# Attention inside a fused f32 kernel: the first key tile's two probability parts stacked in one product

### Which function is being tuned?

```python
# q, k, v: (4, 8, 576, 64) f32; f: (4, 8, 576)
scores = (q @ k.T) / sqrt(64) + cum[:, None] - cum[None, :]   # cum = cumsum(log f)
scores = where(causal, -1e9, scores)
attn = softmax(scores)
x = (attn @ v) -> (2304, 512)
x = (sigmoid(x @ w_gate) * (x @ w_val)) @ w_out               # 512 -> 1536 -> 512
out = elu(x @ w2_in) @ w2_out                                 # 512 -> 2048 -> 512
```

### What was edited?

The remainder of key tile 0 goes to rows 64 to 127 of the rounded part's place, in place of zeros' turned image, by a VectorE instruction of its own; the instruction for the other key tiles starts at tile 1. The 64 values of key tile 0 are loaded twice, to rows 0 to 63 and 64 to 127. One product over 128 rows then sums both parts. Two products of a head fall away: one of 512 columns, one of 64. The turns of 64-row tiles take 64 rows and an identity of 64 columns, so two memsets at the start go.

```diff
+        def first_keys(t):
+            q0, n = (0, 192) if t == 1 else (START[t], P)
+            return pt[0:REST, q0:q0 + n], pt[REST:P, q0:q0 + n], flat[0:REST, t_at(t):t_at(t) + n]
...
-                sp.dma_start(rawv[0:REST, slot, 0, :], v_d[h, 0:REST, :]).then_inc(s_rawv[slot], 16)
+                for a in range(2):
+                    sp.dma_start(rawv[a * REST:(a + 1) * REST, slot, 0, :], v_d[h, 0:REST, :]
+                                 ).then_inc(s_rawv[slot], 16)
...
-            nc.vector.memset(raw[REST:P, :, 4, :, :], 0.0).then_inc(s_zero, 1)
-            nc.vector.memset(rawv[REST:P, :, 0, :], 0.0).then_inc(s_zero, 1)
...
-                cut_lo(dst, src, pt_blocks(0, t)[0]).then_inc(s_ptlo, 1)
+                cut_lo(dst[:, 1:], src[:, 1:], pt_blocks(0, t)[0][:, 1:]).then_inc(s_ptlo, 1)
+                hi_part, lo_part, src = first_keys(t)
+                cut_lo(lo_part, src, hi_part).then_inc(s_ptlo, 1)
...
-                    last = nc.tensor.transpose(flat[:, Q_AT + c * P:Q_AT + (c + 1) * P], both, ident[:, :])
+                    last = nc.tensor.transpose(flat[:, Q_AT + c * P:Q_AT + c * P + n], both, ident[0:n, 0:n])
...
-                    nc.tensor.transpose(flat[:, t_at(1):t_at(1) + P], probs[:, h % 2, 0:P], ident[:, :])
+                    nc.tensor.transpose(flat[:, t_at(1):t_at(1) + REST], probs[0:REST, h % 2, 0:P],
+                                        ident[0:REST, 0:REST])
...
-                for a in range(2):
-                    nc.tensor.matmul(o, vs[:, 0, :], turned_probs(a, 0, 0, 64), start=a == 0, stop=a == 1)
+                nc.tensor.matmul(o, vs[:, 0, :], turned_probs(0, 0, 0, 64), start=True, stop=True)
                 for kt in range(QT):
...
-                    for a in range(2):
+                    for a in range(2 if kt > 0 else 1):
```

More of the change, by code:

```diff
@@ L740, in cut_v @@
                     return
-                pool.wait_ge(s_rawv[h % 3], 32 * (h // 3) + 32)
+                pool.wait_ge(s_rawv[h % 3], 48 * (h // 3) + 48)
                 need(pool, s_pv, h - 2)
@@ L823, in out2_hi @@
                                         ).then_inc(s_ohi, 1)
-            pool.wait_ge(s_zero, 5)
+            pool.wait_ge(s_zero, 3)
             for s in STEPS:
@@ L1368, in _ @@
             pe.wait_ge(s_const, 5)
-            pe.wait_ge(s_zero, 5)
+            pe.wait_ge(s_zero, 3)
             def qk_turn(h):
@@ L1377, in qk_turn @@
                 for c in range(QT):
-                    both = raw[:, h % 3, c, :, :].rearrange("p a d -> p (a d)")
-                    last = nc.tensor.transpose(flat[:, Q_AT + c * P:Q_AT + (c + 1) * P], both, ident[:, :])
+                    n = P if c < QT - 1 else REST
+                    both = raw[0:n, h % 3, c, :, :].rearrange("p a d -> p (a d)")
+                    last = nc.tensor.transpose(flat[:, Q_AT + c * P:Q_AT + c * P + n], both, ident[0:n, 0:n])
                 last.then_inc(s_qt, 1)
@@ L1408, in turn @@
                     return
-                need(pe, s_ptlo, {1: TURNS * h, 2: 0, 3: TURNS * h + 1, 4: TURNS * h + 3}[t])
+                need(pe, s_ptlo, 2 * {1: TURNS * h, 2: 0, 3: TURNS * h + 1, 4: TURNS * h + 3}[t])
                 if t == 1:
                     pe.wait_ge(s_prob, QT * h + 1)
-                    nc.tensor.transpose(flat[:, t_at(1):t_at(1) + P], probs[:, h % 2, 0:P], ident[:, :])
+                    nc.tensor.transpose(flat[:, t_at(1):t_at(1) + REST], probs[0:REST, h % 2, 0:P],
+                                        ident[0:REST, 0:REST])
                 pe.wait_ge(s_prob, QT * h + t + 1)
@@ L1426, in products @@
                 need(pe, s_o, h)
-                pe.wait_ge(s_ptlo, TURNS * h + TURNS)
+                pe.wait_ge(s_ptlo, 2 * (TURNS * h + TURNS))
                 vs = v2[:, h % 3]
                 o = flat[:, Q_AT + 448:Q_AT + 512]
-                for a in range(2):
-                    nc.tensor.matmul(o, vs[:, 0, :], turned_probs(a, 0, 0, 64), start=a == 0, stop=a == 1)
+                nc.tensor.matmul(o, vs[:, 0, :], turned_probs(0, 0, 0, 64), start=True, stop=True)
                 for kt in range(QT):
@@ L1434, in products @@
                     o = flat[:, Q_AT + 512 + q0 - 64:Q_AT + 512 + S - 64]
-                    for a in range(2):
+                    for a in range(2 if kt > 0 else 1):
                         last = nc.tensor.matmul(o, vs[:, kt, :], turned_probs(a, kt, q0, S),
-                                                start=kt == 0 and a == 0, stop=kt == QT - 1 and a == 1)
+                                                start=kt == 0, stop=kt == QT - 1 and a == 1)
                 last.then_inc(s_pv, 1)
```

### Where does the old version spend its time?

How to read it: one execution, slowest core, us unless ns; L and a number is a source line. 1 busy time by engine, 2 the same in 40 slices (tenths; PEclk the granted TensorE clock), 3 DMA queues, 4 the chain that set the end, 5 groups by cost and what they waited for, 6 DMA issues and landing times. The chain is left out here.

```text
span 1079.4 us, 16584 instructions
## 1 busy us (share of the span) xinstructions
PE 1054.2 (98%) x5718; PEld 926.7 (86%) x5718; DVE 578.1 (54%) x1192; ACT 532.4 (49%) x1174; POOL 401.9 (37%) x615
## 2 busy tenths in 40 slices
PE   7999999999999999999999999998998989999998
PEld 6988888888887888888899888998998978888887
DVE  6788777777653643333241244777777664332323
ACT  5777787787772223222221143667766652222222
POOL 4789888777751511000010133444353331000000
PEclk9999999999999999999999999999999999999999
DMA  5777688788744634232130301342433474444423
GB/s 129 177 211 214 158 230 229 197 212 210 202 124 123 212 98 146 67 96 75 47 98 2 117 20 40 113 161 88 147 118 108 156 234 127 137 108 126 137 79 117
DMA packets 148196, 145.36 MB, mean 135 GB/s; under 512 B 66641, under 2 KB 102993, under 8 KB 148113
## 3 DMA queue, kind: packets, MB, share of 16 engines
q1 hardware_dynamic: 147056, 144.04, 46.3%
q10 hardware_dynamic: 1056, 0.26, 0.1%
HBM read 97.00 MB, written 47.26 MB: 134 GB/s over the span
## 5 line engine op out<-in xcount | busy, mean ns | idle before, releaser
L1581 PE MATMUL ps<-wgo,hid 128*128 128x512 f32 x594 | 139.6, 390 | 2.0 <-DVE hid L1138 2.0
L1581 PEld LDWEIGHTS ps<-wgo,hid 128*128 128x128 f32 x594 | 111.8, 188 | 25.9 <-issue 2.3
L1138 DVE TENSOR_TENSOR hid<-xp,hid 128x512 fp32r<-128x512 f32 (+2 forms) x81 | 52.3, 645 | 127.6 <-ACT hid L1036 127.4
L1036 ACT CAST hid<-xp 128x512 fp32r<-128x512 f32 (+1 forms) x80 | 46.0, 578 | 138.9 <-PE ps L1581 138.3
L1441 PE MATMUL ps<-acts,wgo 128*128 128x512 f32 (+2 forms) x306 | 110.6, 361 | 3.6 <-DVE late_vbuf L1138 3.6
L1178 DVE CUSTOM_DVE_ANT_0 probs<-ps,decay 128x576 f32<-128x576 f32 (+4 forms) x160 | 77.0, 487 | 62.3 <-PE ps L1402 60.7
L1442 PE MATMUL ps<-acts,wgo 128*128 128x512 f32 (+2 forms) x306 | 110.4, 361 | 0.0
L1443 PE MATMUL ps<-acts,wgo 128*128 128x512 f32 (+2 forms) x306 | 110.3, 361 | 0.0
L1076 ACT ACTIVATE sig<-ps 128x512 f32<-128x512 f32 (+1 forms) x60 | 33.3, 555 | 140.5 <-PE ps L1443 140.5
L1441 PE MATMUL ps<-acts,wv 128*128 128x512 f32 (+2 forms) x262 | 102.2, 390 | 0.0
L930 ACT ACTIVATE probs<-probs,negmax 128x576 f32<-128x576 f32 (+4 forms) x160 | 89.3, 560 | 17.0 <-DVE negmax L1178 17.0
(11 more groups left out here) (199 smaller groups left out, 2450.6 us busy)
## 6 DMA issues: line engine op xcount, KB each, us to landing
hidden_scratch<-late_acts SPq DMA_DIRECT2D x96, 192.0 KB, 1.9
decay<-cum_scratch SPq DMA_DIRECT2D x62, 288.0 KB, 4.7
xp<-hidden_scratch SPq DMA_DIRECT2D x64, 256.0 KB, 2.7
xp<-x_scratch SPq DMA_DIRECT2D x48, 256.0 KB, 4.1
x_scratch<-xo SPq DMA_DIRECT2D x64, 144.0 KB, 2.9
val_scratch<-gval SPq DMA_DIRECT2D x36, 256.0 KB, 2.7
vbuf<-val_scratch SPq DMA_DIRECT2D x36, 256.0 KB, 2.7
stage<-in_moe_w_out_dram SPq DMA_DIRECT2D x28, 256.0 KB, 3.7
```

What stands on the lines that cost most here:

```text
L1036: nc.scalar.copy(hid[:, n % 2, 0, 0:w], xp[:, n % 4 // 2, n % 2, 0:w]).then_inc(s_g2hi, 1)
L1138: return nc.vector.tensor_tensor(dst, src, hi_part.bitcast(F32), ALU.subtract)
L1581: last = nc.tensor.matmul(o, hid[:, n % 2, a, m * P:(m + 1) * P], out2_w(u)[:, lo, :], start=u == 0 and a + lo == 0, stop=u == U2 - 1 and ...
```

### How fast was the old version?

| what | value |
|---|---|
| time, median of 3 | 1081.34 us (1080.58 to 1083.34) |
| the profiled execution | 1081.16 us, span 1079.4 us |
| busy | PE 1054.2 us (98%), PEld 926.7, DVE 578.1, ACT 532.4, POOL 401.9 |
| attention's value products, last start | 330.9 us |
| L1436, 128x512 | x128, busy 37.3 us, 413 ns mean |
| L1431, 128x64 | x64, busy 10.6 us, 247 ns mean |
| L1412, transposes of query tile 0 | x32, busy 8.9 us |
| L940 ACT, rounded part into `pt` | x128, busy 71.8 us |
| L1138 DVE, remainder into `pt` | x128, busy 81.1 us |

### What did the forecast say?

TensorE's stream was taken to bound the later attention, unless a step waits for another engine. Gains of 1.1 us (early steps), 0.9 us (added-block steps) and 4.8 us (others) made 6.8 us: 1074.5 us forecast, range 1069.5 to 1080.0 us.

### Faster or slower?

Run time went up by 0.82%.

| kernel | time, median | ratio to before, 95% interval |
|---|---|---|
| before | 1081.38 us (1079.63 to 1083.42) | |
| after | 1089.99 us (1088.99 to 1091.16) | 1.0082, [1.007, 1.0094] |

The change makes the kernel slower by 8.6 us. The profiled execution of after took 1089.94 us, with a span of 1088.1 us.

The account below looks back on a forecast made before the run.

Parts of the forecast that it names:

- TensorE's stream bounds the late steps, and the two products are worth 0.34 us a head: Later attention: TensorE has no idle time; dropping one 512-column and one 64-column product saves 0.23 + 0.11 = 0.34 us a head.
- Turns with 64 columns bring next to nothing: TensorE's narrowed turns: next to no gain, since small ones go at the pace of their weight loads.
- Four more VectorE instructions cost 0.05 us each, 0.2 us a head, felt in early steps only: 11 early steps, TensorE waiting for VectorE's remainder before the last turn: 0.2 us fixed cost, leaving 0.1 us gain each.
- About nine late steps with an added block keep most of their length, since the turn waits for GpSimd: Steps where GpSimd adds a next-stage block: first turn already waits 0.20 us for scaled probabilities, so only 0.1 us gain each.
- The sum: 1.1 + 0.9 + 4.8 = 6.8 us: Total gain: 0.1 us for each of 11 early steps, 0.1 us for nine with added blocks, 0.34 us for 14 others.
- The strongest way to no gain: Every step: four added VectorE instructions lengthen the turn-remainder-turn chain by TensorE's gain, about 1082 us; no separate chance given.

### Why was the prediction wrong?

The prediction was 1074.5 us, in a range of 1069.5 to 1080.0; measured were 1089.99 us against 1081.38 us, slower by 8.6 us where it had said faster.

A step below is the distance from the start of one head's first value product to the next head's; late steps are those behind about 115 us, in which TensorE has no idle time.

**The main cause.** The change put two things in each head's step that stop engines from overlapping their own instructions, and together they cost more than the two products save. Without both, the kernel took 0.9959 of the time before; with both, 1.0082. In the change as it stands the second of them, the 64-row turns, weighs more: with it alone undone 4.9 us of the loss went, and it makes nearly all of the loss in late steps.

First, VectorE's remainder of key tile 0 is written from row 64 on, between instructions that write from row 0 on. In the changed kernel with its turns back at 128 rows, moving that address to row 0 alone (which leaves this remainder out of the result) brought 1076.7 instead of 1084.0 us (0.9959 of before instead of 1.0037, 8.4 us by the ratios); with that address moved alone, the old kernel with a split remainder took 1091.9 instead of 1081.0 us (1.0103 instead of 0.9998). Four such instructions in a row took 1.50 us shifted and 1.15 us not, about 0.12 us for each of the three changes of the start row. The Trainium skill, page "VectorE: DVE Perf Modes", section "Two Vector instructions with no wait between them", says the same in a model of the engine: an instruction whose output starts in another group of 32 rows than the last output to the same memory is held until all earlier ones have finished. The runs agree.

Second, the turns of 64 rows. With turns of 128 rows in their place the changed kernel took 1084.0 us instead of 1090.0 (1.0037 of before instead of 1.0082, 4.9 us); alone in the old kernel they made 1093.1 us (1.0113 of before, 12 us). A 64-row weight load among 128-row ones came 0.50 us after the load before it, where a 128-row one came after 0.21 us, and the step grew by 0.25 and 0.29 us at its two turns. The effects do not add: both lie in the same loop, and a TensorE that is held up at its turns waits less for the remainder. The traces show which of the two decides where, by the time from the first head to the eleventh and from there to the last, against before:

| kernel | first ten steps | the other 21 |
|---|---|---|
| changed kernel | +3.9 us | +6.0 us |
| changed, turns of 128 rows | +3.4 us | +1.5 us |
| changed, turns of 128 rows, remainder from row 0 | -0.7 us | -2.8 us |
| before, with 64-row turns | +1.4 us | +9.9 us |

In the first ten steps the shifted remainder makes the loss. In the others the 64-row turns do: there a step of the changed kernel grew by -0.33 + 0.54 = 0.21 us, with three waits for the remainder in all from 120 to 335 us, against 41 once the turns had 128 rows again. The change with the shift alone taken out was not run; an estimate from this table (-0.7 + 1.4 early, instead of +3.9, and nothing late) is that it would still take about 1087 us.

Point by point:

- *TensorE's stream bounds the late steps, and the two products are worth 0.34 us a head.* Right in the kernel before: they measured 0.33 us (from the first value product's weight load to the next scores 1.73 instead of 2.06 us). Without the shifted write and the 64-row turns, a late step fell from 9.93 to 9.61 us.
- *Turns with 64 columns bring next to nothing.* For the columns nothing speaks against it: weight loads for 64 columns and 128 rows come 0.11 us apart (two in 0.22 us), like those of turns of 128 columns (five in 0.54 us). But this was the step that failed first: the prediction priced the turns by their columns and did not ask what their 64 contraction rows do. It counted 0 where the late step shows +0.54 us.
- *Four more VectorE instructions cost 0.05 us each, 0.2 us a head, felt in early steps only.* That was nearly right for instructions that write from the same row: with the remainder split in the kernel before, four in place of two took 1.15 instead of 1.02 us, 0.065 us each, early steps grew by 0.2 us, and the time stayed at a ratio of 0.9998. It was wrong for these: they cost 0.24 us each where four stand in a row (1.50 instead of 1.02 us), and 0.19 us in the last turn (1.01 instead of 0.82 us). At that price the chain from turn to remainder to next turn sets late steps too, once the turns have 128 rows: 9.86 us, where the saved products should have made it 9.60.
- *About nine late steps with an added block keep most of their length, since the turn waits for GpSimd.* Right in kind, too many: the wait of 0.20 us stood in five of the nine. Without the two costs three of the nine kept their length (10.48, 10.15 and 10.15 us), three came out longer for another reason (next point), and the last three shortened like any other, from 9.93 us to between 9.62 and 9.64 us.
- *The sum: 1.1 + 0.9 + 4.8 = 6.8 us.* It counts 11 + 9 + 14 = 34 steps, and only 32 have value products; with the first two steps left out it is 6.6 us. Even the kernel without the two costs won only 4.4 us (0.9959 of before; 3.5 us from the first head to the last): early steps from the fourth on did not shorten (the fifth took 9.75 against 9.78 us), and three late steps lost 2.1 us, in which GpSimd waited for their block.
- *The strongest way to no gain was that the added VectorE instructions lengthen the chain in every step: 1082 us.* That is one of the two mechanisms, though not for the reason given, a wait between the score maxima: the split without the shift left late steps at 9.92 us. With this mechanism alone, the changed kernel took 1084.0 us. Its chance was put too low, and the other, the 64-row turns, was not seen.

### What carries over to other kernels?

An instruction's duration is not its price; what it does to its neighbours' overlap can be more. Before splitting a VectorE instruction, look at whether the halves write from the same start row, and before cutting a turn to fewer rows, whether its neighbours in TensorE's stream have the same number: the rows of zeros cost nothing here, the change of shape did. Try each part of such a change alone: here one part (stacked products) was worth having, one was nearly harmless by itself (the split), and two small-looking details of address and shape turned a gain of 0.41% into a loss of 0.82%.

### What did the runs show of the hardware?

- TensorE: the 64-row by 128-column weight load of a turn between loads of 128 rows came after 0.31 us without a load, behind the scores of 448 columns, and after 0.17 us behind four turns. The load itself takes 0.14 us either way. From 20 to 335 us it is seen 30 times at each place.
- TensorE: weight loads of 128 rows for outputs of 64 columns come 0.11 us apart at the turns of queries and keys, as those of turns of 128 columns do.
- VectorE: two subtractions in a row that write from the same start row overlap so far that the second instruction costs 0.065 us beyond its columns (four took 1.15 us where two with the same columns took 1.02); with start rows 0 and 64 in turn, each change costs another 0.12 us (four took 1.50 us). The number of rows makes little difference: 280 ns for 128x128, 284 ns for 64x128 shifted and 273 ns not shifted.
